# mLSTM in chunks of 64 with both heads of a pair on one tile, and the routing products moved between the pairs

**Profile.** The page is one execution under the profiler, slowest core; times in us unless marked ns, Lnnn a source line. Parts: engine busy times, 40 slices in busy tenths (PEclk is TensorE's granted clock), DMA queues, the critical chain, the costliest instruction groups (busy, mean ns, idle before and its releaser), DMA issues.

```text
span 408.8 us, 9424 instructions
## 1 busy us (share of the span) xinstructions
PE 377.7 (92%) x2714; PEld 348.8 (85%) x2715; DVE 286.5 (70%) x533; ACT 227.0 (56%) x409; POOL 182.6 (45%) x215
## 2 busy tenths in 40 slices
PE   0899998899999999999999999979899999999883
PEld 0658887699999999999999999868789898998773
DVE  6989999668655787576975888669348856426741
ACT  6736873554456645655446765474256866525840
POOL 6413344335556666343253554024422884623471
PEclk9979999999999999999999999999999999999999
DMA  7979764344233322342456457532317995821110
GB/s 188 297 269 322 239 184 150 107 136 130 80 103 94 110 72 55 87 156 75 138 161 190 164 174 257 185 99 86 142 44 256 357 334 172 299 78 35 31 36 14
DMA packets 30516, 62.45 MB, mean 153 GB/s; under 512 B 9150, under 2 KB 20929, under 8 KB 29842
## 3 DMA queue, kind: packets, MB, share of 16 engines
q1 hardware_dynamic: 28610, 56.58, 43.7%
q0 software_dynamic: 1808, 5.31, 4.0%
q10 hardware_dynamic: 64, 0.15, 0.1%
HBM read 55.17 MB, written 5.85 MB: 149 GB/s over the span
## 4 chain that ended last, share of the span: by engine, by line
PE 72%; DMA 8%; DVE 6%; issue 5%; SPq 4%; ACT 3%; POOL 2%; DVEq 0%; POOLq 0%; ACTq 0%
PE ps L1761 7%; PE ps L1763 7%; PE ps L1762 7%; PE ps L1725 5%; PE ps L1727 5%; PE ps L1726 5%; PE ps L1945 4%; DMA wout_t<-w_out_t 3%; PE ps L1947 3%; PE ps L1946 3%; PE ps L1878 3%; PE ps L1730 3%; PE ps L1729 3%; PE ps L1880 3%; PE ps L1879 2%
## 5 line engine op out<-in xcount | busy, mean ns | idle before, releaser
L988 ACT ACTIVATE soft<-ps 128x384 f32<-128x384 f32 x64 | 31.5, 492 | 68.6 <-PE ps L1730 66.9
L1281 DVE SCALAR_TENSOR_TENSOR gsum<-ps,soft 128x384 f32<-128x384 f32 x64 | 35.6, 557 | 41.5 <-ACT soft L996 40.9
L739 POOL TENSOR_TENSOR win_lo<-win_raw,win_hi 128x256 fp32r<-128x256 f32 x32 | 27.2, 850 | 83.4 <-DVE win_hi L1266 83.0
L1761 PE MATMUL ps<-wout_hi,ghi 128*128 128x336 f32 x192 | 61.0, 318 | 0.0
L1762 PE MATMUL ps<-wout_lo,ghi 128*128 128x336 f32 x192 | 60.7, 316 | 0.0
L1763 PE MATMUL ps<-wout_hi,glo 128*128 128x336 f32 x192 | 60.6, 316 | 0.0
L1725 PE MATMUL ps<-xhi,win_hi 128*128 128x384 f32 x124 | 42.3, 341 | 1.6 <-DVE gsum L1281 1.2
L1727 PE MATMUL ps<-xhi,win_lo 128*128 128x384 f32 x124 | 41.9, 338 | 0.0
L1726 PE MATMUL ps<-xlo,win_hi 128*128 128x384 f32 x124 | 41.9, 338 | 0.0
L1945 PE MATMUL ps<-split,hthi 128*128 (+1 forms) x120 | 38.3, 319 | 3.2 <-DVE htlo L1457 2.6
L1947 PE MATMUL ps<-split,htlo 128*128 (+1 forms) x120 | 37.0, 309 | 0.0
(11 more groups left out here) (268 smaller groups left out, 968.2 us busy)
## 6 DMA issues: line engine op xcount, KB each, us to landing
e1raw<-w_e SPq DMA_DIRECT2D x24, 512.0 KB
e2raw<-w_e SPq DMA_DIRECT2D x16, 640.0 KB
win_raw<-w_in SPq DMA_DIRECT2D x32, 192.0 KB, 2.7
wout_raw<-w_out SPq DMA_DIRECT2D x32, 160.0 KB, 2.1
kq<-kq_t SPq DMA_DIRECT2D x16, 240.0 KB
wout_t<-w_out_t SPq DMA_DIRECT2D x3, 1024.0 KB, 14.2
og<-o_t SPq DMA_DIRECT2D x2, 1152.0 KB, 8.1
kr<-k_rows SPq DMA_DIRECT2D x8, 240.0 KB, 4.0
```

The source lines that it names most:

```text
L1281: dve.scalar_tensor_tensor(half(gsum, hf), ps[:, hf, 0:S // 2], 0.0, half(soft, hf), ALU.max, ALU.add).then_inc(g_done, 1)
L1761: pe.matmul(o, ghi[u][:, cols], wout_hi[u][:, :], start=opens, stop=False, skip_group_check=True)
```

**Old kernel.**

| what | before |
|---|---|
| device time, median of 3 runs | 411.64 us (410.35 to 412.8) |
| span of the profiled execution | 408.8 us |
| TensorE matmul busy | 377.7 us (92%), 2714 instructions |
| VectorE busy | 286.5 us (70%) |
| ScalarE busy | 227.0 us (56%) |
| GpSimd busy | 182.6 us (45%) |
| chain that ended last | TensorE 72%, DMA 8%, VectorE 6%, issue 5% |
| first scan of d_w begins | 13.15 us |
| pair 3's outputs are copied by ScalarE | from 55.77 us |
| last rows of the first batch's normaliser land | 74.87 us |

**Task.**

```python
for t in range(S):
    kt, vt, qt = (k[:, :, t], v[:, :, t], q[:, :, t])
    m_new = np.maximum(f_gate[:, :, t] + m, i_gate[:, :, t])
    f_stab = np.exp(f_gate[:, :, t] + m - m_new)
    i_stab = np.exp(i_gate[:, :, t] - m_new)
    m = m_new
    C = f_stab[:, :, None, None] * C + i_stab[:, :, None, None] * np.einsum('bhd,bhe->bhde', vt, kt)
    n = f_stab[:, :, None] * n + i_stab[:, :, None] * kt
    h_tilde = np.einsum('bhde,bhe->bhd', C, qt)
    nq = np.einsum('bhd,bhd->bh', n, qt)[:, :, None]
    denom = np.maximum(np.abs(nq), 1.0)
    o = 1.0 / (1.0 + np.exp(-o_gate[:, :, t]))
    y[:, :, t] = o * h_tilde / denom
...
h = x @ w_in
g = np.maximum(h, 0.0) + np.log1p(np.exp(-np.abs(h)))
x = g @ w_out
...
logits = x @ w_gate
```

**Patch.** A chunk is now 64 steps, so there are 12. One tile of 128 partitions holds both heads of a pair, 64 partitions each: the scan of decays, the weighing and the products of keys and of values take both heads in one instruction of 768 (480, 440) columns, and the state scan has 11 chunk starts instead of 5. The casts of f write a tile for both heads. TensorE's products work on a quarter of the array each (scores, updates and outputs of one head use partitions and output rows 0 to 63, those of the other 64 to 127). The turned w_out is loaded in three parts between the loads of later pairs; the routing product of part k stands behind the outputs of pair k (0 to 2), its turn in the turn of pair 3. The first loads of the dense weights and the second batch's output gates come later, and the ScalarE table for exp and ln is loaded after turn 5 instead of turn 3.

```diff
+
+FIRST_CASTS = [("f", 0, 2), ("f", 1, 6), ("d", 0, 4), ("f", 2, 2)]
 
 
 def cast_table():
 
-    number, place, before, last = {}, {}, {}, {}
-    for n, (kind, j, k, at) in enumerate(itertools.chain(first_casts(), *(casts_of(j) for j in range(PAIRS)))):
...
-            for k in range(KT):
+            def load_turned(k):
+
                 sp.dma_start(wout_t[:, k, :], w_out_t[:, k * F1:(k + 1) * F1]).then_inc(wt_loaded[k], 16)
+
+            load_turned(0)
             def load_in(f, u):
                 sp.dma_start(win_raw[u][:, :, :], w_in[f].rearrange("p (k n) -> p k n", k=KT)).then_inc(win_loaded[u], 16)
 
                 for u in range(2):
                     half_loads(b, i, u)
 
-            sp.wait_ge(wt_loaded[1], 16)
             load_rows(2)
-            sp.wait_ge(wt_loaded[2], 16)
             load_kq(3)
-            sp.dma_start(og[0][:, :, :], o_t[0]).then_inc(og_loaded[0], 16)
+            load_turned(1)
             load_rows(3)
             load_kq(4)
-            for u in range(2):
-                load_in(u, u)
-                load_out(u, u)
-            sp.dma_start(og[1][:, :, :], o_t[1]).then_inc(og_loaded[1], 16)
-            sp.wait_ge(w_route_done, 1)
-            for u in range(2):
-                load_route(u, u)
+            load_turned(2)
             store_pair(0)
             load_rows(4)
             load_kq(5)
+            sp.dma_start(og[0][:, :, :], o_t[0]).then_inc(og_loaded[0], 16)
             store_pair(1)
             load_rows(5)
             load_kq(6)
             store_pair(2)
             load_rows(6)
             load_kq(7)
+            for u in range(2):
+                load_in(u, u)
+                load_out(u, u)
+            store_pair(3)
             store_normaliser(0, 0, EARLY, 1, rden_early)
             load_rows(7)
-            store_pair(3)
+            sp.wait_ge(w_route_done, 1)
+            for u in range(2):
+                load_route(u, u)
+            sp.dma_start(og[1][:, :, :], o_t[1]).then_inc(og_loaded[1], 16)
             sp.wait_ge(rden_early, 16)
             for piece in spreads(0, EARLY):
...
+            read_cast(*FIRST_CASTS[0])
+            gate_rows()
             act.wait_ge(istab_ready, 1)
             gate_column(0)
             gate_column(1)
-            for n, cast in enumerate(first_casts()):
-                read_cast(*cast)
-                if n == 5:
-                    act.wait_ge(d_ready, 1)
-                    nc.scalar.copy(d_parts[0:GROWS, :], d_row[:, :]).then_inc(d_high, 1)
-                    act.preload_act_table_set("sigmoid_and_others")
-                if n == 7:
-                    carries(0)
+            read_cast(*FIRST_CASTS[1])
+            act.wait_ge(d_ready, 1)
+            nc.scalar.copy(d_parts[0:GROWS, :], d_row[:, :]).then_inc(d_high, 1)
+            act.preload_act_table_set("sigmoid_and_others")
+            read_cast(*FIRST_CASTS[2])
+            carries(0)
+            read_cast(*FIRST_CASTS[3])
...
                     read_cast(*cast)
-                if j == 0:
+                if j == KT:
...
-                if j == 0:
+                if j == KT:
                     turned_weights()
-                for cast in casts_of(j)[2:]:
+                for cast in casts_of(j)[1:]:
                     read_cast(*cast)
 
-            for j, gates_opened in enumerate(([0], [1, 2], [3, 4], [5])):
+            for j, gates_opened in enumerate(([], [0], [1, 2], [])):
                 iteration(j)
                 for n in gates_opened:
                     open_gate(n // KT, n % KT)
-            act.preload_act_table_set("natural_log_exp_and_others")
             iteration(4)
             act.wait_ge(win_loaded[0], 16)
             nc.scalar.copy(win_hi[0][:, :, :], win_raw[0][:, :, :]).then_inc(win_hi_done, 1)
             iteration(5)
+            for k in range(KT):
+                open_gate(1, k)
+            act.preload_act_table_set("natural_log_exp_and_others")
             iteration(6)
             iteration(7)
...
+
+            def scan(j):
 
                 u = j % 2
-                dve.wait_ge(cast_read, CASTS["f", j, 1 + h])
+                dve.wait_ge(cast_read, CASTS["f", j])
                 if j >= 2:
-                    dve.wait_ge(kw_done, 2 * j + h - 3)
-                    dve.wait_ge(p_done, 2 * j + h - 3)
-                dve.tensor_tensor_scan(d_w[u][:, h, :], f_all[u][:, h, :], ident6[:, :, :].rearrange("p c t -> p (c t)"),
+                    dve.wait_ge(kw_done, j - 1)
+                    dve.wait_ge(p_done, j - 1)
+                dve.tensor_tensor_scan(d_w[u][:, :, :].rearrange("p c t -> p (c t)"), f_all[j % 3][:, :], ident_s[:, :, :].rearrange("p c t -> p (c t)"),
                                        0.0, ALU.mult, ALU.add).then_inc(scan_done, 1)
 
             def states(j):
 
...
                 dve.wait_ge(scores_ready, j + 1)
+                dve.wait_ge(scan_done, j + 1)
                 if j >= 2:
                     dve.wait_ge(pv_done, j - 1)
-                for h in range(2):
-                    dve.wait_ge(scan_done, 2 * j + h + 1)
...
+
+            def cast(kind, j, at):
+
+                if CAST_BEFORE[kind, j]:
+                    pe.wait_ge(cast_read, CAST_BEFORE[kind, j])
+                both = pick[:, 2 * j:2 * j + 2, :].rearrange("p n m -> p (n m)")
+                for cols in (slice(0, 512), slice(512, S)):
+                    to = banks(at, 2, S)[:, cols]
                     if kind == "f":
-                        last = pe.matmul(to, pick[:, 2 * j + first // S, :], f_parts[:, cols], start=True, stop=True)
-                    elif first < S and j == 0:
...
-                    elif first < S:
-                        last = pe.matmul(to, d_pick, d_parts[:, cols], start=True, stop=True)
+                        last = pe.matmul(to, both, f_parts[:, cols], start=True, stop=True)
+                    elif j == 0:
+                        last = pe.matmul(to, both[0:HEADS, :].bitcast(F32), d_row[0:HEADS, cols], start=True, stop=True)
+                    else:
+                        last = pe.matmul(to, both, d_parts[:, cols], start=True, stop=True)
                 last.then_inc(cast_ready, 1)
 
-            def score(j, h, c):
+            def scores(j):
 
                 u = j % 3
-                at = slice(c * P, (c + 1) * P)
-                rows = slice(HALF * h, HALF * h + D)
-                to = banks(0, 3, 2 * S)[:, h * S + c * P:h * S + (c + 1) * P]
-                return pe.matmul(to, kq[u][rows, 0, at], kq[u][rows, 1, at], start=True, stop=True)
-
-            def scores(j):
-
-                pe.wait_ge(kq_loaded[j % 3], 32 * (j // 3) + 32)
+                pe.wait_ge(kq_loaded[u], 32 * (j // 3) + 32)
                 if j >= 1:
-                    pe.wait_ge(p_done, 2 * j)
-                for c in range(NC):
-                    if c == 4:
-                        pe.wait_ge(scores_parted, j + 1)
-                    score(j, 0, c)
-                    last = score(j, 1, c)
-                    if c == 1:
-                        last.then_inc(scores_parted, 1)
+                    pe.wait_ge(p_done, j)
+                for c in range(NCH):
+                    at = slice(c * HALF, (c + 1) * HALF)
+                    for h in range(2):
+                        rows = slice(HALF * h, HALF * h + D)
+                        last = pe.matmul(banks(0, 2, S)[HALF * h:HALF * h + HALF, at], kq[u][rows, 0, at], kq[u][rows, 1, at], start=True, stop=True)
                 last.then_inc(scores_ready, 1)
 
             def updates(j):
                     pe.wait_ge(state_done, j)
                 pe.wait_ge(v1_ready, j + 1)
                 pe.wait_ge(column_ready, j + 1)
-                for h in range(2):
-                    pe.wait_ge(kw_done, 2 * j + h + 1)
-                    for c in range(NC - 1):
-                        at = ps[HALF * h:HALF * h + D, 5, 0:V1 * (NC - 1)].rearrange("p (v c) -> p v c", c=NC - 1)[:, :, c]
-                        last = pe.matmul(at, kw[u][:, h * NC + c, :], v1[j % 3][:, h * NC + c, :], start=True, stop=True)
-                    last.then_inc(update_ready, 1)
-
-            def outputs(j, between=None):
+                pe.wait_ge(kw_done, j + 1)
+                for c in range(NCH - 1):
+                    for h in range(2):
+                        rows = slice(HALF * h, HALF * h + HALF)
+                        at = ps[HALF * h:HALF * h + D, 4, 0:V1 * (NCH - 1)].rearrange("p (v c) -> p v c", c=NCH - 1)[:, :, c]
+                        last = pe.matmul(at, kw[u][rows, c, :], v1[j % 3][rows, c, :], start=True, stop=True)
+                last.then_inc(update_ready, 1)
+
+            def outputs(j):
 
                 u = j % 2
-                pe.wait_ge(p_done, 2 * j + 2)
+                pe.wait_ge(p_done, j + 1)
                 if j >= 1:
                     pe.wait_ge(num_done, j)
-                for c in range(NC):
-                    at = slice(c * P, (c + 1) * P)
```

(150 more changed lines are left out.)

55 lines of the change are left out of this document (28 added, 27 removed).

**After the run.** Slower: a run takes 4.4% more time than it did.

The changed kernel takes 430.76 us (median of 5 runs, 428.29 to 432.08) against 411.64 us before (410.35 to 412.8). The ratio is 1.0443, 95% interval 1.0403 to 1.0482: it is slower by some 19 us, outside the range that was forecast. The profiled execution spans 426.2 us against 408.8. All of the loss comes ahead of the dense stage: the first product of that stage's second tile begins at 102.08 us, before at 82.55, and some 2 us of these 19.5 come back by the end.

The account below looks back on a forecast made before the run. The prediction took TensorE to remain the limit in the pairs' loop, where VectorE was also fully busy before. Its terms, -3.5 - 2.5 + 3.0 + 0 for the loop, about -3 us, gave 408.5 us, range 403 to 416.

Parts of the forecast that it names:

- TensorE remains the limit; a pair then needs 6.2 to 7.0 us: Pairs' loop: TensorE's products and casts were to take 6.2 to 7.0 us per pair, against 6.53 before.
- The estimate of 27 to 33 ns for every product: Pairs' loop, TensorE: each of 184 products per pair at half the former score's time, 5.0 to 6.1 us together.
- The strongest way to the slower side: Pairs' loop: if TensorE can't go under 39 ns per product, a pair needs 8.3 us; kernel ends near 417 us.
- 3.5 us gained ahead of the loop: Ahead of the pairs' loop: without routing products and doubled scans there, the first state scan starts about 3.5 us earlier.
- 3.0 us for the routing products in the loop: Pairs' loop: three routing products return inside it at 0.99 us each, adding 3.0 us.
- 0 for the loop: Pairs' loop: apart from the routing products, its narrower products and fewer casts were to change the kernel's time by 0.
- 2.5 us from pair 3's copy: ScalarE, pair 3: with a table load moved away from its copy, the normaliser for the dense stage comes 2.5 us sooner.

**Why the prediction was wrong.**

The main cause of the outcome, a loss of 19 us where a gain of 3 was forecast, is that two loads were moved behind the point where ScalarE waits for them; the prediction put nothing down for them. It followed the moved table load and the moved routing products, but not the two moved loads of the output gates (1152 KB each) and their sigmoids. The changed kernel issues the first gate load at 42.44 us, before at 25.6, while its sigmoid stands ahead of ScalarE's copy of the third turn's first cast. ScalarE waits 11.5 us for it, and TensorE stops for 7 us and then has a granted clock of 0.50. The second gate load is issued at 78.3 us, before at 32.9. ScalarE waits 4.5 us for it; TensorE, which was late already, stood only 1.2 us for it in the changed kernel, but 3.1 us where the first load alone was early again. With both loads early again (24.4 and 43.2 us) the changed kernel took 418.2 us in place of 430.8. With only these loads, their sigmoids and the table load moved, the kernel before went from 411.6 to 425.6 us, and TensorE stood 8.0 and 5.2 us behind the two gates. So the gates are shown from both sides: 12.6 of the 19 us in the changed kernel, and 14.0 us in the kernel before, where the table load went with them. The deadline of a load is set by where its consumer stands in the program order of its engine, not by when its result is needed.

Term by term, what the prediction had summed:

- "TensorE remains the limit; a pair then needs 6.2 to 7.0 us": right. A pair took 6.7 us where nothing stopped it, before 6.53, and VectorE, relieved by about 2 us per pair, gave nothing. The estimate of 27 to 33 ns for every product was right in the mean (1.55 + 0.88 + 1.34 + 1.88 us from start to start, by 184, is 31 ns) and by luck for its parts: updates took 20 ns and state products 43. The strongest way to the slower side, no product under 39 ns, did not happen; only the state products stayed above that. Its 417 us also doesn't follow from its own 8.3 us for a pair: that is 1.8 us more in each of seven or eight turns, 12 to 14 us on top of 408.5, less a slack that was given no number. The Trainium skill, "TensorE: Matmul & The Clock Gate", section "Wait — 56ns, not 53.3ns?", says that the time from start to start doesn't fall below about 25 ns however few the columns. The updates here, with the two heads in separate quarters, came every 20 ns on average, the second head's product 6 to 10 ns behind the first's, so for products in two quarters the measured time is lower.
- "3.5 us gained ahead of the loop": mis-sized. The first state scan began at 24.36 us in place of 25.59, a gain of 1.2. Up to 31.8 us the narrow products ran at half their later pace (48 scores in 2.83 us at 25.3, in 1.61 at 35.9). The windows give a granted clock of 1.00 there, but that is no reading: the trace's record of the clock begins at 31.84 us, just where the pace doubles, and in the kernel before it is at full clock from 25.38 us on. The outputs of pair 0 ended at 34.4 us, before at 33.8: the gain was gone before the first pair was done. Nor is the slow start all of it. With only the first gate load early again the full pace came at 25.4 us and pair 0 was done at 31.5, but TensorE then stood 0.5 and 1.7 us inside its groups, and pair 3 began no sooner (43.9 us against 43.6).
- "3.0 us for the routing products in the loop": each took its 1.0 us as read. All that the placement cost beyond the gates is 1.6 to 2.3 us by the medians, the difference between 415.9 us with chunks of 64 alone and 417.4 to 418.2 with the gates loaded early; the single times of these kernels overlap, so the size is not settled.
- "0 for the loop": failed by 4.4 us, what chunks of 64 alone cost (415.9 against 411.5). TensorE stops once for 1.1 us in the middle of pair 4's state products, with no semaphore to wait for, and its granted clock is 0.50 for some 7 us behind that; the two together took 4.2 us of TensorE's time by the durations of the groups. They are the largest piece but not the whole account: pair 0 also ends 2.0 us later than before and each of the next turns takes 0.2 to 0.3 us more. When 16 unused products were put ahead of everything, the stop came exactly 16 products earlier in the work, so its place is one of the instruction stream. The next part of the stream was late: a pair has 184 products in place of 88, each with a weight load, the instruction queue carried 23 packets in place of 17, all eleven such stops in the six kernels with chunks of 64 stand at counts of products that lie whole multiples of 126.3 apart, and each ends 1.3 to 1.6 us after a packet of instructions has landed. What delays a packet was not measured.
- "2.5 us from pair 3's copy", by moving the table load away from it: it did not come. The copy moved from 55.8 to 68.0 us, as the first gate's stop lies ahead of it. Counted from the end of pair 3's state products it came after 1.45 us in place of 2.34, 0.9 us sooner, and it did so too with chunks of 64 alone, where the table load stands at its former place: the moved table load gave nothing there.

The Trainium skill, "Runtime: NRT & Kernel Launch", section "Instruction fetch mechanics", says that an engine's instruction memory is refilled in blocks of 16 KiB by a queue of its own, and that the cost of crossing a block is mostly hidden. The packets here have that size. That it is hidden holds for the kernel with wide products, which has no stop inside a group from 24 to 84 us. With narrow ones the stops were 0.5 to 2.3 us at a time in the six kernels with chunks of 64, and there the measurement decides.

**What to carry to other kernels.**

Before a load is moved later, find its first consumer in each engine's program order and ask what stands behind that consumer: a sigmoid that nobody needs yet held up a copy that everybody needed. Count the pause of TensorE and the half clock behind it together, where there is one: a stop of 1.1 us came to 4.2 us of TensorE's time. Not every stop has it; behind one of 1.5 us in the kernel before (ahead of 67.57 us) and one of 1.7 us with the first gate load alone early, the granted clock stayed at 1.00. Halving the width of products on an engine that is already the limit bought no time there, though a score went from 64 to 32 ns, since a pair has 184 products in place of 88. VectorE's relief of 2 us for a pair brought nothing while TensorE had as much to do as before. A group of short products that stops with no semaphore shown is worth counting: stops at the same count of products in several traces point at the instruction stream.

**What the runs showed that was not expected.**

- Products of 64 partitions by 40 weights and 41 columns, alternating between the two heads' quarters, started every 20 ns on average; the same 41 columns on all 128 partitions had taken 39 ns.
- A stop of TensorE inside an unbroken group, put down to "issue", of 1.09 us with chunks of 64 alone, 2.34 us in the changed kernel and 2.16 us with both gate loads together, always with 15 of 44 products left; 16 products added far ahead moved it to 31 left. In the count of all products it stood behind the 1103rd each time.
- Behind stops of only 1.1 us in TensorE's work the granted clock was 0.50 (1.2 GHz) from 66 to 70 us. The full clock came at 31.8 us in the changed kernel, at 25.4 where only the first gate load was early again, and at 33.2 where both were, apart; ahead of it products ran at half pace, though the windows print a granted clock of 1.00 there.
